# Where a step's output products stand relative to the attention's visit, in a fused attention and two-MLP kernel

**Profile.** One profiled execution on the slowest core, in us unless ns is written; L12 is line 12 of the kernel. 1 busy time (PEld: TensorE's weight loads), 2 busy tenths in 40 slices (PEclk: granted clock), 3 DMA queues, 4 the chain that ended last, 5 costly groups with the idle time before them and its releaser, 6 DMA issues.

```text
span 830.3 us, 15819 instructions
## 1 busy us (share of the span) xinstructions
PE 820.7 (99%) x6180; PEld 678.2 (82%) x6180; DVE 503.8 (61%) x734; ACT 341.4 (41%) x632; POOL 368.0 (44%) x282
## 2 busy tenths in 40 slices
PE   8999999999999999999999999999999999999998
PEld 7888888888888888888887788887888887888886
DVE  8987545555555545541345788869755569655533
ACT  4664343343334334333454443348322257422322
POOL 2664444343434443333468677544233334333433
PEclk9999999999999999999999999999999999999999
DMA  9743223323332223210114333352321122422002
GB/s 356 311 112 96 45 74 77 108 76 81 88 79 73 72 77 107 77 36 6 49 65 176 118 129 136 117 190 96 136 103 61 68 91 95 171 96 93 3 1 78
DMA packets 70925, 83.47 MB, mean 101 GB/s; under 512 B 51392, under 2 KB 58048, under 8 KB 70848
## 3 DMA queue, kind: packets, MB, share of 16 engines
q1 hardware_dynamic: 70848, 82.43, 30.0%
HBM read 62.36 MB, written 18.09 MB: 97 GB/s over the span
## 4 chain that ended last, share of the span: by engine, by line
PE 95%; DVE 2%; POOL 1%; issue 1%; DMA 0%; ACT 0%; DVEq 0%; POOLq 0%; ACTq 0%
PE h_ps L1730 23%; PE o_ps L1738 23%; PE o_ps L1779 12%; PE att_all L1779 11%; PE h_ps L1845 6%; PE h_ps L1852 6%; PE h_ps L1849 6%; PE h_ps L1864 1%; PE att_all L1628 1%; PE att_all L1612 1%; PE att_all L1679 1%; POOL x_lo L797 1%; PE att_all L1703 1%; DVE x_mid L1178 0%; DVE x_mid L1186 0%
## 5 line engine op out<-in xcount | busy, mean ns | idle before, releaser
L777 POOL TENSOR_TENSOR g_parts<-h_act,g_parts 128x512 fp32r<-128x512 f32 x94 | 130.4, 1387 | 233.8 <-ACT g_parts L911 233.6
L1738 PE MATMUL o_ps<-g_parts,w_out_hi 128*128 128x512 f32 x564 | 160.0, 389 | 0.0
L1264 DVE SCALAR_TENSOR_TENSOR h_act<-h_gate,h_ps 128x512 f32<-128x512 f32 x96 | 65.3, 680 | 132.5 <-ACT h_gate L905 132.5
L1738 PEld LDWEIGHTS o_ps<-g_parts,w_out_hi 128*128 128x128 f32 x564 | 105.9, 188 | 22.0
L911 ACT ACTIVATE g_parts<-h_act 128x512 fp32r<-128x512 f32 x94 | 59.4, 632 | 125.1 <-PE o_ps L1738 100.4
L905 ACT ACTIVATE h_gate<-h_ps 128x512 f32<-128x512 f32 x96 | 57.2, 595 | 104.6 <-PE h_ps L1730 104.6
L1845 PE MATMUL h_ps<-x_hi,w_hi 128*128 128x512 f32 x225 | 88.4, 393 | 2.3 <-DVE other_sum L1403 0.9
L1849 PE MATMUL h_ps<-x_lo,w_hi 128*128 128x512 f32 x225 | 87.6, 389 | 0.0
L1852 PE MATMUL h_ps<-x_hi,w_lo 128*128 128x512 f32 x225 | 87.6, 389 | 0.0
L1738 PE MATMUL o_ps<-g_parts,w_out_lo 128*128 128x512 f32 x282 | 80.8, 389 | 0.0
L1730 PE MATMUL h_ps<-x_even,w_in_hi 128*128 128x512 f32 x288 | 74.9, 395 | 0.0
(11 more groups left out here) (239 smaller groups left out, 1530.2 us busy)
## 6 DMA issues: line engine op xcount, KB each, us to landing
inputs<-att_in SPq DMA_DIRECT2D x18, 772.0 KB, 4.5
w_hi<-w_kept SPq DMA_DIRECT2D x10, 960.0 KB, 4.7
w_lo<-w_kept SPq DMA_DIRECT2D x10, 960.0 KB, 6.7
w_out_raw<-w_out SPq DMA_DIRECT2D x8, 768.0 KB, 9.2
w_kept<-w_hi SPq DMA_DIRECT2D x5, 960.0 KB, 5.7
w_kept<-w_lo SPq DMA_DIRECT2D x5, 960.0 KB, 7.6
result<-x_mid SPq DMA_DIRECT2D x17, 256.0 KB, 2.4
inputs<-v_in SPq DMA_DIRECT2D x20, 192.0 KB, 2.8
```

The costliest lines, as they stand in the source:

```text
L777: nc.gpsimd.tensor_tensor(first_g(g, 1), h_act[:, g % 2, :], first_g(g, 0).bitcast(F32), ALU.subtract).then_inc(g_lo, 1)
L1264: nc.vector.scalar_tensor_tensor(h_act[:, g % 2, :], h_gate[:, g % 2, :], 1.0, h_ps[g % 2][:, :], ALU.min, ALU.mult).then_inc(act_made, 1)
L1738: return nc.tensor.matmul(o_ps[m][:, :], w[:, f, m * P:(m + 1) * P], first_g(g, part), start=f == 0 and w is w_out_hi and part == 0, stop= ...
```

**Old kernel.**

- median of 3 runs: 832.01 us (831.99 to 832.07)
- the profiled execution: 832.06 us, span 830.3 us
- TensorE matmul busy: 820.7 us (99%), 6180 matmuls
- weight loads (overlap the matmuls): 678.2 us (82%)
- VectorE: 503.8 us (61%)
- ScalarE: 341.4 us (41%)
- GpSimd: 368.0 us (44%)
- chain that ended last: TensorE 95%, VectorE 2%, GpSimd 1%, issue 1%
- first products (line 1730) on it, output products (line 1738): 23%, 23%
- TensorE clock granted: full in all 40 slices

**Task.**

```python
for t in range(S):
    state = alpha[:, :, t, :, None] * state + np.einsum('bhd,bhe->bhde', k[:, :, t], v[:, :, t])
    y[:, :, t] = np.einsum('bhd,bhde->bhe', q[:, :, t], state)
...
h = x @ w_in                      # 384 -> 2048
g = h * np.clip(h + 3.0, 0.0, 6.0) / 6.0
x = g @ w_out                     # 2048 -> 384
...
h = x @ w_in2
r = np.maximum(h, 0.0)
return (r * r) @ w_out2
```

**Patch.** The output products of step g-2 are issued behind the visit of step g in place of ahead of it. In the steps without a visit nothing changes.

```diff
             for g in range(STEPS):
                 hidden(g)
-                if LAG <= g < STEPS - LAG:
-                    for c in range(KT):
-                        project_part(g - LAG, c)
                 for t in tiles_at(g, attend_at):
                     wait_for_visit(t)
                     carry_on(t, 0)
                     attend(t)
                     if BATCH < t <= LAST_SUMMED + 1:
                         add_up(t - 1)
                 for t in tiles_at(g, score_at):
                     score_later(t)
                 for t in tiles_at(g, attend_at):
                     carry_crossed(t)
+                if LAG <= g < STEPS - LAG:
+                    for c in range(KT):
+                        project_part(g - LAG, c)
                 if g == STEPS - FT + 8:
```

**After the run.** The edit cost 3.4% of the run time.

| | before | after |
|---|---|---|
| median | 832.03 us (831.99 to 832.07, 4 runs) | 859.94 us (859.73 to 860.18, 4 runs) |
| ratio to before | | 1.0335, 95% interval 1.0322 to 1.0347 |
| profiled span | 830.3 us | 858.2 us |

The change costs 27.9 us. The forecast was 854 us with a range that ended at 859. The first two parts of the page after: busy time of each engine, and the chain that ended last by engine and by line. The first line answers to the earlier trace rows.

What follows compares the result with a forecast made beforehand. TensorE was taken to set the time, busy 820.7 us of a span of 830.3. Stalls of 21 us in 15 later visits plus a guessed 1 us in the first block gave a forecast of 854 us, between 848 and 859.

Steps and rivals of the forecast that it cites:

- The main term: Visits to tiles 9 to 23: scores stall for GpSimd's scaled queries, 15 x 1.4 = 21 us.
- the first block's term: First block's visits: queries scaled two steps ahead, but VectorE and GpSimd run late; 1 us added, a guess.
- is needed only two steps later and should cost nothing: Product's buffers: their release comes about 2 us later, is needed only two steps later, and should cost nothing.
- That the visit's other inputs are made two steps ahead or more: Visit's inputs other than the scaled queries: made two steps ahead or more; no loss put on them.
- That TensorE would not win anything back: TensorE after a stalled visit: no slack later to win the stall back, so it goes into the time.
- The gap ahead of each visit, which might have closed: Ahead of visits: about 0.1 us closes, with shape switches 20 x 0.15 = 3 us, for 829 us; chance of faster 0.03.

**Why the prediction was right in kind and too small.**

The kernel became 27.9 us slower (859.94 us for 832.03) because an engine with no spare time was asked to start the attention's visit 2.04 us sooner, while the engines that prepare its inputs stayed where they were.

**The main term was right.** It was forecast that the visits of the later blocks would stall for the next tile's scaled queries: these end 0.69 us ahead of the scores, the visit moves up by 2.04 us, so 1.35 us and 0.05 for the signal are lost in each of 15 visits, 21 us. Measured were 1.39 us a visit. With the new order in the later blocks alone the kernel took 852.65 us, 20.5 more. With a third or two thirds of the nine products behind the visit, the loss of a later visit was 0.06 and 0.71 us, for shifts of 0.68 and 1.36: a slack of 0.69 us, and then one for one. With the scaling put ahead of the low part in GpSimd's program, in those blocks alone, and nothing else touched, 859.94 became 839.25. So about 20.5 us, three quarters of the whole, are the late queries.

**The step that failed is the first block's term.** It was put at 1 us, called a guess, on the ground that VectorE and GpSimd run late there. It is 6.8 us: with the new order in the first block alone the kernel took 838.95 us. All four visits of that block waited for queries, although these are scaled two steps ahead there. Behind the size stand two statements that did not hold there:

- That the later release of the product's buffers "is needed only two steps later and should cost nothing". For TensorE's own products that held: the steps behind the visits keep their 4.08 us. But ScalarE's high part waits for that release, and ScalarE's program has the copy of the visit's outputs behind it. In the first block a weight split stands between them as well. The copies came at 48.75 us where 44.57 was possible, VectorE sat idle for them and did everything else of the step late, and so the next visit, three steps on, missed its keys or values (0.5 to 0.9 us) and its queries (0.6 to 0.9 us). Only the order on ScalarE turned, the kernel took 854.00 us in place of 859.94, and the second to fourth visits of the first block were back at 6.23 to 6.25 us. In the later blocks, with four steps between visits and no weight split, ScalarE's order cost nothing: their steps are the same with and without this repair (7.61 and 7.62 us), and also where the wait for queries no longer hides anything (6.23 to 6.26 us with and without). Which of these two makes the difference was not tried.
- That the visit's other inputs are made two steps ahead or more. For the first visit VectorE decays the state and masks the scores one step ahead: the mask ended at 41.91 us, and TensorE stood idle for 0.74 us until 42.01, then 0.66 us more for the queries. These had been ready 0.79 us ahead of the scores in the kernel before; 2.04 - 0.79 + 0.05 is 1.30 us, what this visit lost, so this much could have been forecast. It is nearly all that is left with ScalarE's order turned everywhere and GpSimd's in the later blocks: 833.22 us.

**That TensorE would not win anything back was right.** With both of these repairs and the first visit left in the old order the kernel took 832.28 us, within the error of the 832.03 before. The gap ahead of each visit, which might have closed, did not: nine wide matmuls take 2.04 us to issue, and the visit starts 0.09 us behind that both in the old order (361.38 + 2.04 = 363.42, visit at 363.51) and in the new (385.96 + 2.04 = 388.00, visit at 388.09). The slow first matmuls behind a visit only changed lines, from the first products (4.21 for 4.08 us in the step) to the output products (0.96 for 0.84 us for three). The Trainium skill, TensorEngine Tiling (Array Packing), section Tiling Modes, states that changing the tiling mode drains TensorE; the trace fits that, with about 0.2 us for a visit wherever it stands; that it is this drain is not shown, no run here parts it from other causes.

**What stays open:** a pause of 0.46 us inside the fourth visit of the first block, 1.04 us with three of the products behind the visit, for which the trace shows no releaser. It is absent with ScalarE's order turned, but also with the new order in the first block alone; why a pause falls inside a group of matmuls was not found.

**What to carry to other kernels.**

Before work is moved up on the busiest engine, take for each input the distance between its end and its first use: the shift less this slack is the stall; with 0.05 us for the signal it was right to 0.01 us here, fifteen times over. Then follow what moved down as well: whoever waits for it holds up all that stands behind it in its own in-order program, and a release that is early enough for its own buffer can still be late for the neighbour behind it in the queue. Do this for each stage by itself: four visits, three of which had at least twice the slack for their queries, made a quarter of the loss, because there the keys, values and queries themselves came later. And a repair that was free in the later blocks made one visit of the first 3.8 us longer.

**What the runs showed of the hardware.**

In the first block VectorE and GpSimd slowed each other. A 112x384 float product on VectorE, with both operands in SBUF, takes 0.56 us, and took 3.39 us while GpSimd ended a product and did two 128x512 subtractions; a 112x512 product on GpSimd takes 1.2 us and took 2.70 beside a 128x1536 subtraction on VectorE. The Trainium skill, GPSIMD Engine Reference, section Key points, states that GpSimd shares its SBUF interfaces with VectorE and contends with VectorE instructions that have two SBUF inputs; the trace agrees, and shows a factor of 6 at its worst. With both repairs on the old order of products the decay and the two subtractions started 0.50 us apart, as in the case above (0.49), and there the decay took 1.04 us and the subtractions 2.96 in place of 2.48: the other engine was held up. What decides it, no run shows. The times scattered along with it: the kernel with both repairs, GpSimd's in all blocks, that had this in its first visit ran in 833.25 to 838.36 us, the one with GpSimd's in the later blocks alone, without it, in 833.12 to 833.37; that the one causes the other was not tried.
